# Attention step with the scores ahead of the transposes and the row maximum ahead of the low parts

### What is the reference?

```python
# q, k, v: (2, 8, 768, 64), proj: (64, 6)
q_bits = (einsum('bhsd,dk->bhsk', q, proj) > 0)
k_bits = (einsum('bhsd,dk->bhsk', k, proj) > 0)
q_bucket = sum(q_bits * 2 ** arange(6), axis=-1)
k_bucket = sum(k_bits * 2 ** arange(6), axis=-1)
scores = q @ k.T / sqrt(64)
scores = where(q_bucket == k_bucket, scores, -1e9)
attn = exp(scores - max(scores))
attn = attn / (sum(attn) + 1e-9)
x = (attn @ v)                     # gathered to (1536, 512)
x = (silu(x @ w_gate) * (x @ w_val)) @ w_out
h = x @ w_in
out = (max(h, 0) + alpha * min(h, 0)) @ w_out2
```

### What does the change do?

VectorE's step takes the row maximum of the tile two ahead first and then the low parts; TensorE's step computes the scores of the tile two ahead first and then transposes its own tile. ScalarE's program is the same.

```diff
@@ VectorE, step(i, j, t)
                 if ends:
                     x_sum(i, j - 1, t // GROUP)
-                prob_lo(i, j, t)
                 if nxt:
                     row_max(*nxt)
+                prob_lo(i, j, t)
                 if t == 3:
                     row_sums(i, j, 0)
@@ TensorE, step(i, j, t)
                 pe.wait_ge(exp_ok, (2 * i + j) * NT + t + 1)
-                for hf in range(2):
-                    u = open_unit(i, j, "P", t, hf)
-                    transposes(u, [prob[:, t % 2, n * P:n * P + P] for n in range(3 * hf, 3 * hf + 3)])
                 if t < NT - 2:
                     scores(i, j, t + 2)
                 elif hd != HEADS - 1:
                     scores(i, j + 1, t + 2 - NT)
+                for hf in range(2):
+                    u = open_unit(i, j, "P", t, hf)
+                    transposes(u, [prob[:, t % 2, n * P:n * P + P] for n in range(3 * hf, 3 * hf + 3)])
                 if t >= GROUP:
                     values(i, j, 0, t - GROUP)
```

### What did one profiled run look like?

How to read it: one execution, slowest core, us unless ns; L and a number is a source line. 1 busy time by engine, 2 the same in 40 slices (tenths; PEclk the granted TensorE clock), 3 DMA queues, 4 the chain that set the end, 5 groups by cost and what they waited for, 6 DMA issues and landing times.

```text
span 913.1 us, 15071 instructions
## 1 busy us (share of the span) xinstructions
PE 876.2 (96%) x4928; PEld 796.4 (87%) x4928; DVE 580.6 (64%) x950; ACT 430.5 (47%) x769; POOL 351.0 (38%) x289
## 2 busy tenths in 40 slices
PE   5899999999999989999999999999999999999998
PEld 3778777777877879999999998999999999889987
DVE  1799999999999977888303434434888700544333
ACT  2678777887877864434222222224344322222222
POOL 5533344433344213455533322333545543323321
PEclk9999999999999999999999999999999999999999
DMA  4000000100002001211122212214122112222111
GB/s 124 27 27 27 26 26 26 52 26 26 26 26 73 1 1 46 69 48 56 53 64 77 67 63 69 69 34 156 52 69 63 51 53 75 70 69 64 51 57 69
DMA packets 70853, 48.53 MB, mean 53 GB/s; under 512 B 5552, under 2 KB 65456, under 8 KB 70832
## 3 DMA queue, kind: packets, MB, share of 16 engines
q1 hardware_dynamic: 70832, 48.26, 17.4%
HBM read 45.10 MB, written 3.15 MB: 53 GB/s over the span
## 4 chain that ended last, share of the span: by engine, by line
PE 85%; DVE 9%; issue 4%; ACT 1%; DMA 0%; POOL 0%; SPq 0%; DVEq 0%; ACTq 0%; POOLq 0%
PE psum L1009 21%; PE psum L1011 21%; PE psum L1010 21%; PE psum L876 9%; PE psum L959 6%; DVE negmax L683 3%; DVE pt_lo L673 2%; PE psum L929 2%; PE psum L932 2%; DVE o_sum L724 1%; PE psum L899 1%; PE psum L943 1%; ACT pt_hi L483 1%; PE psum L898 1%; DVE rbias L694 1%
## 5 line engine op out<-in xcount | busy, mean ns | idle before, releaser
L413 POOL TENSOR_TENSOR w_lo<-w_raw,w_hi 128x1024 fp32r<-128x1024 f32 x74 | 177.6, 2400 | 275.3 <-ACT w_hi L517 275.3
L1009 PE MATMUL psum<-x_hi,w_hi 128*128 128x384 f32 x640 | 214.7, 335 | 1.7 <-DVE gf L829 1.7
L1011 PE MATMUL psum<-x_hi,w_lo 128*128 128x384 f32 x640 | 214.2, 335 | 0.0
L1010 PE MATMUL psum<-x_lo,w_hi 128*128 128x384 f32 x640 | 213.9, 334 | 0.0
L517 ACT ACTIVATE w_hi<-w_raw 128x1024 fp32r<-128x1024 f32 x74 | 78.3, 1060 | 173.3 <-PE psum L1011 173.2
L800 DVE RECIPROCAL expg<-expg 128x768 f32<-128x768 f32 x24 | 118.9, 4953 | 40.2 <-ACT expg L576 40.2
L1009 PEld LDWEIGHTS psum<-x_hi,w_hi 128*128 128x128 f32 x640 | 120.1, 188 | 4.4 <-issue 2.3
L1010 PEld LDWEIGHTS psum<-x_lo,w_hi 128*128 128x128 f32 x640 | 120.2, 188 | 1.3
L1011 PEld LDWEIGHTS psum<-x_hi,w_lo 128*128 128x128 f32 x640 | 120.1, 188 | 0.0
L827 DVE TENSOR_SCALAR neg<-psum,alpha_c 128x384 f32<-128x384 f32 x64 | 39.3, 614 | 103.7 <-PE psum L1011 103.7
L483 ACT ACTIVATE pt_hi<-psum 128x384 fp32r<-128x384 f32 x192 | 83.8, 489 | 43.1 <-PE psum L876 42.6
(11 more groups left out here) (78 smaller groups left out, 1470.9 us busy)
## 6 DMA issues: line engine op xcount, KB each, us to landing
w_raw<-moe_w_in SPq DMA_DIRECT2D x30, 256.0 KB, 2.7
w_raw<-moe_w_out SPq DMA_DIRECT2D x30, 256.0 KB, 2.8
w_raw<-moe_w_gate SPq DMA_DIRECT2D x24, 256.0 KB, 3.0
w_raw<-moe_w_val SPq DMA_DIRECT2D x24, 256.0 KB, 3.3
w_raw<-moe_w_out SPq DMA_DIRECT2D x32, 192.0 KB, 2.6
raw<-q SPq DMA_DIRECT2D x16, 192.0 KB, 2.4
raw<-k SPq DMA_DIRECT2D x16, 192.0 KB, 2.5
raw<-v SPq DMA_DIRECT2D x16, 192.0 KB, 3.1
```

What stands on the lines that cost most here:

```text
L413: nc.gpsimd.tensor_tensor(w_lo[:, slot, :], w_raw[:, slot, :], w_hi[:, slot, :].bitcast(fp32), ALU.subtract).then_inc(wlo_ok, 1)
L1009: nc.tensor.matmul(dst, ah, bh, start=first and n == 0, stop=False)
L1010: nc.tensor.matmul(dst, ah, bl, start=False, stop=False)
L1011: ins = nc.tensor.matmul(dst, al, bh, start=False, stop=last and n == len(pairs) - 1)
```

### How fast was the old version?

| what | value |
|---|---|
| time, median of 3 runs | 910.92 us (910.84 to 911.0) |
| span of the profiled execution | 913.1 us |
| TensorE (PE) busy | 876.2 us, 96% |
| its weight loads (PEld) busy | 796.4 us, 87% |
| VectorE (DVE) busy | 580.6 us, 64% |
| ScalarE (ACT) busy | 430.5 us, 47% |
| GpSimd (POOL) busy | 351.0 us, 38% |

### What was predicted before the run?

Bound in turn by TensorE (steps 5 and 0) and VectorE (steps 1 to 3); the loop's 0.4 to 0.7 us a head, 6 to 11 us in all, with the saved wait counting little, gave 919 us, range 908 to 926.

### Did it help?

Change in run time: +3.2%.

The changed kernel takes 941.55 us (940.35 to 942.74), against 910.95 us before: ratio 1.0325, 95% interval 1.0297 to 1.0352, so 30.6 us slower. The profiled execution spans 940.8 us against 913.1 us; that pair of traces shows 27.7 us of the loss, because the profiled execution of before was some 4 us longer than its timed runs (a run of 910.83 us has a span of 909.0 us).

What follows compares the result with a forecast made beforehand.

Steps and rivals of the forecast that it cites:

- the loop through the exponential: Attention: transposes, high parts, exponential, next transposes; 2.34 us with 0.43 us slack, which the moved scores, 0.79 us, would enter.
- The turn of the loop: One pass in the attention from transposes to next transposes, scores included: 3.13 us, some 3.2 us with hand-overs.
- What the loop costs: Steps 1 to 5 of a head: four turns, 12.5 to 12.8 us against 12.13 us; 6 to 11 us lost in all.
- VectorE is then no longer last: Attention: with the scores in the loop, VectorE no longer finishes last, so its saved wait counts little.
- The rest of the head stays bound by TensorE: Each attention head outside step 1 to step 5: TensorE still sets the time; no separate size given.
- The gain is at most about 5 us: VectorE in the attention: the maximum two tiles ahead fills the wait for the high parts, 4.9 us over 14 steps.
- a little more: Attention: later low parts also hold back ring banks for the preparation of later heads; a small added loss, no number.
- The saved wait hiding the loop, the way to 906 us: Rival: VectorE's chain through steps 1 to 3 sets the period, hiding TensorE's loop; about 906 us; faster had 0.22.

### Why was the prediction wrong?

The prediction had the direction, 919 us with a range of 908 to 926 us, and foresaw 8 of the measured 30.6 us. The main cause is the one that it named, the loop through the exponential, and it was undersized; the part that it took for a small gain is a second cost.

**The cause.** The steps of the attention form a loop: an exponential frees its score banks and gives a tile, TensorE transposes the tile, ScalarE reads the high parts and then takes the next exponential. With the four score matmuls put ahead of the transposes they stand inside this loop, and TensorE, done with its other work, waits for the next exponential: 33.4 us at its weight loads in the changed kernel against 4.1 us before. With the scores moved and VectorE's order left as it was, the kernel took 933.86 us, 23.0 of the 30.6 us. With only two of the four score matmuls ahead it took 917.30 us, 6.0 us over the kernel before. With all four ahead and an exponential that is 0.32 us shorter, a turn of the loop shortened by 0.31 us in the mean in three of four steps.

**The turn of the loop: right.** The prediction made it 3.13 us, 3.2 us with hand-overs. Measured: 3.21 and 3.23 us in the changed kernel, 3.24 and 3.22 us with the scores alone moved.

**What the loop costs: undersized, the step that failed first.** The prediction set four turns, 12.5 to 12.8 us, against 12.13 us from step 1 to step 5 before, 0.4 to 0.7 us a head. Heads alternate, and it had read the longer one: its neighbour took 200.44 - 188.57 = 11.87 us, mean 12.00 us. And not every turn is the bare loop: with the scores alone moved one of the four takes longer, 3.37 us in one head and 3.60 us in the next, where TensorE waits 0.93 us for VectorE's sums, so "VectorE is then no longer last" does not hold there. The two heads take 13.05 and 13.26 us, mean 13.16 us: 1.16 us more a head, twice the forecast, 19 us in 16 heads. These are traces whose spans differ by 931.6 - 913.1 = 18.5 us; the timed runs lose 23.0 us, 1.4 us a head. In the full change the two heads take 13.52 and 12.98 us, mean 13.25 us.

**"The rest of the head stays bound by TensorE": failed for the full change.** Two heads, from step 1 to step 1, take 208.14 - 168.78 = 39.36 us before and 222.54 - 179.58 = 42.96 us after, and 215.99 - 174.37 = 41.62 us with the scores alone moved. Less steps 1 to 4, steps 5 and 0 take 7.68 us a head before and 8.23 us after, 0.55 us more, 9 us in all; with the scores alone moved they take 7.66 us, no more than before. So this part comes from VectorE's half of the change. Against the scores alone moved it lies in step 0: 3.76 to 4.03 us in the changed kernel, 3.31 to 3.33 us with the scores alone moved (3.47 to 3.49 us before). There the second half of the key transposes waits for a ring bank until VectorE has made the low parts (13 waits at the weight loads between 60 and 380 us, 5.2 us in all, and no such wait before or with the scores alone moved).

**"The gain is at most about 5 us" for the maximum ahead of the low parts: wrong in sign.** The wait that it was to fill did fall, from 4.9 to 2.1 us. But the low parts are what empties a ring bank, and they now stand behind a maximum that waits for scores: TensorE waits 9.9 us for them instead of 2.5 us, and VectorE then waits for TensorE in turn, 11.7 us instead of 6.7 us for the hash bits of the queries, and 5.5 us for the inverse row sums that TensorE spreads. With the maximum put ahead and the scores left behind the transposes, the kernel took 956.63 us, 45.8 us slower than before; on top of the moved scores the maximum ahead costs 941.55 - 933.86 = 7.7 us. The prediction named the held banks, but as "a little more", with no number.

**The saved wait hiding the loop, the way to 906 us: did not come.** TensorE's wait for the sums of the output fell from 18.0 to 2.5 us, so part of the loop did hide in it, but the 29.3 us of new waits for the exponential are more than that wait held.

**What stays open.** How the two costs share the full change depends on the order in which they are added, since the moved scores shelter the maximum. An exponential over half of the keys, 0.32 us shorter, took 7.0 us from the changed kernel, where TensorE's waits for the exponential fell by 19.3 us and its waits for VectorE rose by 18.3 us. It took 6.9 us from the kernel before as well, though TensorE hardly waits for the exponential there; two heads show most of that in the step that waits for VectorE's sums, and why the sums come earlier was not followed. Putting the low parts first in step 4 alone gave 941.17 us, so the wait there is not the last 7.7 us. The traces place most of them in step 0; no run put the low parts first in step 0 alone to confirm it.

### What carries over to other kernels?

Before moving work ahead on an in-order engine, close the loop that the moved work enters: add every engine's part up to the point where it starts again, and compare the turn with the spacing of the steps in all alternating iterations, not in one. Then ask of what was moved back which buffer its reading frees: here a subtraction for which TensorE waited 2.5 us in all is what returns a PSUM bank, and delaying it alone cost 45.8 us. Two halves of a change can each cost and still shelter one another, so run each alone.

### What did the runs show of the hardware?

TensorE's clock can fall in a stage where TensorE is busy most of the time. In the changed kernel's profile the granted clock is 1.00 from 12 to 24 us, with TensorE busy for 10.30 us, and 0.59 and 0.56 in the next 12 us, mostly at the lower of its two levels, 1.2 GHz (stretch: us, busy time of each engine and its instructions, granted clock, DMA share, GB/s):

```profile
12.00:24.00 12.00, 10.30 (x49) 7.38 (x48) 5.90 (x12) 5.92 (x13) 5.91 (x9) 1.00 0.17 49
24.00:30.00 6.00, 5.46 (x27) 4.66 (x25) 3.06 (x6) 4.36 (x9) 5.40 (x4) 0.59 0.00 0
30.00:36.00 6.00, 4.77 (x15) 3.07 (x14) 4.28 (x9) 3.32 (x8) 5.13 (x8) 0.56 0.01 3
```

Just before it fell, TensorE had waited 1.70 us for an exponential. In the kernel before, the stretch from 24 to 36 us has 1.00. Two of the four timed runs had a mean clock of 0.994 and took 942.68 and 942.74 us; the two with 0.999 and 1.000 took 940.43 and 940.35 us, so such a fall goes with about 2.3 us here and is no part of the main cause. The Trainium skill (TensorE: Matmul & The Clock Gate, Part 1) says that the clock passes in full or at half, by how busy the engine has lately been; the rows, 1.00 and means between half and full, are in keeping with two levels.

Tiny VectorE operations can take a GpSimd operation's time. In the changed kernel an addition on 128x3 elements took 0.96 us, where the same one took 0.16 us at 200.36 us. Its end, 211.42 us, comes 0.03 us behind that of a GpSimd subtraction, 211.39 us, and in each of the 13 times from 60 to 320 us that this addition starts within that subtraction it ends 0.02 or 0.03 us behind it:

```profile
210.46 0.96 DVE L702 TENSOR_SCALAR rinv<-rsum 128x3 f32<-128x3 f32 x1
```

```profile
210.39 1.00 POOL L350 TENSOR_TENSOR split<-raw,split 128x384 fp32r<-128x384 f32 x1
```

The Trainium skill (SBUF — State Buffer, "SBUF: two separate sides") says that VectorE, for operations in a two-port mode or with two inputs in SBUF, and GpSimd share a pair of ports under an exclusive lock, so that the later one blocks; these rows agree that the later one waits, and do not show which kind the addition is. Such a wait can stand on the path that TensorE waits for: in the kernel before, the bias at 214.86 us took 0.94 us, to 215.80 us, beside a GpSimd subtraction that ended at 215.79 us, and the sums for which TensorE waited 1.25 us come right behind it. No run here moved GpSimd's work to price it.
